# Inverting the softmax sums after their transpose instead of before it, with a new order of the steps in the attention loop

**Trace summary.** One profiled execution on the slowest core, in us unless ns is written; L12 is line 12 of the kernel. 1 busy time (PEld: TensorE's weight loads), 2 busy tenths in 40 slices (PEclk: granted clock), 3 DMA queues, 4 the chain that ended last, 5 costly groups with the idle time before them and its releaser, 6 DMA issues.

```text
span 1019.0 us, 21204 instructions
## 1 busy us (share of the span) xinstructions
PE 977.6 (96%) x7008; PEld 918.5 (90%) x7008; DVE 632.1 (62%) x1234; ACT 536.9 (53%) x1280; POOL 299.3 (29%) x291
## 2 busy tenths in 40 slices
PE   4999999999999889999999999999999999999997
PEld 3888888888888789999999997879999999999997
DVE  6999999999999889876678763553122221221220
ACT  4999999999999854444444443542112121131120
POOL 6777777777777241000000001350000000000000
PEclk9999999999999989999999999999999999999999
DMA  4232332322221010000000001310000000000000
GB/s 104 77 81 74 96 85 75 81 74 58 58 56 37 20 62 1 1 0 0 0 0 0 0 0 62 124 62 1 21 5 24 1 23 23 0 23 23 0 23 23
DMA packets 72958, 37.71 MB, mean 37 GB/s; under 512 B 63168, under 2 KB 64224, under 8 KB 72928
## 3 DMA queue, kind: packets, MB, share of 16 engines
q1 hardware_dynamic: 72640, 37.00, 13.1%
q10 hardware_dynamic: 288, 0.33, 0.1%
HBM read 32.51 MB, written 4.80 MB: 37 GB/s over the span
## 4 chain that ended last, share of the span: by engine, by line
PE 74%; DVE 12%; issue 9%; ACT 4%; DVEq 1%; DMA 0%; SPq 0%; ACTq 0%
PE psum L645 20%; PE psum L647 19%; PE psum L646 19%; PE psum L633 5%; PE psum L595 4%; PE psum L613 3%; DVE pT_lo L1084 3%; DVE neg_max L1067 3%; DVE inverted L1090 1%; DVE kT_lo L1051 1%; PE psum L733 1%; PE psum L809 1%; PE psum L584 1%; ACT o_lo L867 1%; DVE qT L1040 1%
## 5 line engine op out<-in xcount | busy, mean ns | idle before, releaser
L1016 ACT ACTIVATE h_hi<-psum 128x288 fp32r<-128x288 f32 x96 | 39.5, 411 | 245.8 <-PE psum L647 245.8
L613 PE MATMUL psum<-ident,probs 128*128 128x128 f32 x800 | 125.3, 278 | 7.1 <-DVE pT_lo L1084 5.4
L1067 DVE TENSOR_REDUCE neg_max<-psum 128x1 f32<-128x576 f32 (+1 forms) x160 | 120.0, 750 | 4.6 <-PE psum L595 2.8
L1259 DVE SCALAR_TENSOR_TENSOR h_lo<-psum,h_hi 128x288 fp32r<-128x288 f32 x96 | 43.9, 457 | 125.8 <-ACT h_hi L1016 125.8
L847 ACT ACTIVATE probs<-psum,neg_max 128x576 f32<-128x576 f32 (+1 forms) x160 | 118.2, 739 | 5.1 <-DVE neg_max L1067 3.5
L613 PEld LDWEIGHTS psum<-ident,probs 128*128 128x128 f32 x800 | 94.1, 140 | 27.4 <-DVE pT_lo L1084 22.2
L645 PE MATMUL psum<-u_hi,wc_hi 128*128 128x288 f32 x384 | 114.3, 298 | 0.2 <-DVEq L1253 0.2
L645 PE MATMUL psum<-h_hi,wc_hi 128*128 128x288 f32 x384 | 113.7, 296 | 0.0
L646 PE MATMUL psum<-u_lo,wc_hi 128*128 128x288 f32 x384 | 113.3, 295 | 0.0
L646 PE MATMUL psum<-h_lo,wc_hi 128*128 128x288 f32 x384 | 113.3, 295 | 0.0
L647 PE MATMUL psum<-h_hi,wc_lo 128*128 128x288 f32 x384 | 112.9, 294 | 0.0
(11 more groups left out here) (131 smaller groups left out, 2777.1 us busy)
## 6 DMA issues: line engine op xcount, KB each, us to landing
stage_w<-in_moe_w_ch_dram SPq DMA_DIRECT2D x8, 768.0 KB, 4.5
rb<-sum_rows SPq DMA_DIRECT2D x32, 144.0 KB, 2.9
out_dram<-stage_out SPq DMA_DIRECT2D x8, 576.0 KB, 3.7
raw_qk<-in_q_dram SPq DMA_DIRECT2D x32, 128.0 KB, 2.2
raw_qk<-in_k_dram SPq DMA_DIRECT2D x32, 128.0 KB, 2.3
raw_v<-in_v_dram SPq DMA_DIRECT2D x32, 128.0 KB, 2.1
w_raw<-in_moe_w_k_dram SPq DMA_DIRECT2D x4, 512.0 KB, 3.6
w_raw<-in_moe_w_v_dram SPq DMA_DIRECT2D x4, 512.0 KB, 3.5
```

The costliest lines, as they stand in the source:

```text
L613: ins = t.transpose(bank[:, at:at + P], probs[i][:, tile, at_key:at_key + P], ident[:, :])
L1016: a.activation(h2_hi[:, f, :], psum[:, f % 4, 0:HALF], ACT.Relu).then_inc(h2_hi_ready, 1)
L1067: d_.tensor_reduce(neg_max[0:m, at:at + 1], score_banks[at][0:m, :, 0:HALF], AX.XY, ALU.max, negate=True).then_inc(maxed, 1)
L1259: d_.scalar_tensor_tensor(out=h2_lo[:, f, :], in0=psum[:, f % 4, 0:HALF], scalar=0.0, in1=h2_hi[:, f, :], op0=ALU.max, op1=ALU.subtract).t ...
```

**Old kernel.**

| | value |
|---|---|
| median of 3 runs | 1021.55 us |
| the profiled execution | 1021.0 us, span 1019.0 us |
| busy, share of the span | PE 96%, PEld 90%, DVE 62%, ACT 53%, POOL 29% |
| granted TensorE clock, mean | 0.996 |
| chain that ended last, by engine | PE 74%, DVE 12%, issue 9%, ACT 4% |
| the inversion's first step (line 1090) on that chain | 1% |

**Reference program.**

```python
q_rot, k_rot = (rotate(q), rotate(k))
scores = scale * np.matmul(q_rot, k_rot.transpose(0, 1, 3, 2))
scores = scores - np.max(scores, axis=-1, keepdims=True)
attn = np.exp(scores)
attn = attn / (np.sum(attn, axis=-1, keepdims=True) + 1e-09)
attn_out = np.matmul(attn, v)
# x = attn_out as (batch, seq, heads * dim)
# gated mixer:   k = relu(xk @ w_k); v = (k * k) @ w_v; x = sigmoid(xr @ w_r) * v
# token/channel: u = x + (relu(x.T @ w_tok1) @ w_tok2).T; out = u + relu(u @ w_ch1) @ w_ch2
```

**Change tried.** The sums are transposed as they are, copied out by ScalarE into o_lo, and then VectorE inverts them from there, as 5 partitions x 128 columns, into a tile of their own that the transfer reads. The inversion (I0) moves from the second place of VectorE's list to the last (in the closing slot: behind the first output step). The wait of ScalarE's copy for an earlier transfer goes; VectorE's inversion waits for an earlier transfer instead. The orders of the steps on all three engines are changed too: TensorE transposes two units before it scores the first tile, ScalarE takes the first exponential behind three steps of preparation and splits the values earlier, and VectorE takes two low parts before the second maximum and the last step of preparation behind the last maximum.

```diff
--- before.py
+++ after.py
@@ -62,13 +62,13 @@
 
 
 
-    ORDER = steps("S0 T0 T1 S1 T2 P0 V0 T3 V1 V2 S2 T4 T5 P1 S3 V3 T6 V4 T7 V5 S4 V6 V7")
-    ACT_ORDER = steps("H0 H1 E0 H2 P0 P1 P2 H3 E1 O0 H4 H5 P3 E2 H6 H7 E3 v0 O1 E4")
-    DVE_ORDER = steps("M0 I0 M1 L1 L2 P0 P1 L3 P2 M2 O0 L4 L5 M3 P3 L6 L7 M4 O1")
+    ORDER = steps("T0 T1 S0 P0 T2 S1 V0 T3 T4 V1 S2 V2 T5 S3 T6 P1 V3 T7 V4 S4 V5 V6 V7")
+    ACT_ORDER = steps("H0 H1 P0 H2 P1 P2 E0 H3 H4 E1 O0 H5 v0 E2 H6 H7 P3 E3 O1 E4")
+    DVE_ORDER = steps("M0 L1 L2 M1 P0 P1 L3 L4 P2 M2 O0 L5 M3 L6 L7 M4 P3 O1 I0")
 
     LAST_ORDER = steps("T0 T1 V0 V1 T2 T3 V2 T4 V3 K0 T5 V4 K1 T6 V5 K2 T7 V6 K3 V7")
     LAST_ACT_ORDER = steps("H0 H1 X0 H2 X1 H3 O0 X2 H4 X3 H5 X4 H6 X5 H7 X6 O1 X7")
-    LAST_DVE_ORDER = steps("I0 L0 L1 X0 L2 X1 L3 O0 X2 L4 X3 L5 X4 L6 X5 L7 X6 O1 X7")
+    LAST_DVE_ORDER = steps("L0 L1 X0 L2 X1 L3 O0 I0 X2 L4 X3 L5 X4 L6 X5 L7 X6 O1 X7")
 
 
 
@@ -168,8 +168,8 @@
         r = Region(RB, END)
         rb = r("rb", [P, S])
         neg_max = r("neg_max", [P, 2])
-        sums = r("sums", [P, 2, NT])
-        inverted = r("inverted", [P, 2, P])
+        sums = r("sums", [P, 2, P])
+        inverted = r("inverted", [P, P])
 
         r = Region(GATED_W, END)
         first_cos = r("first_cos", [P, 2, NT, D])
@@ -374,14 +374,14 @@
                 sp.dma_start(w1_raw[:, bass.ds(it * UNIT, UNIT)].rearrange("p (t n) -> p t n", t=tiles), src).then_inc(w1_in, 16)
 
             def sums_out(it, kk):
-                sp.wait_ge(o_lo_ready, upto(it, kk, 2, 1))
+                sp.wait_ge(sum_inv, upto(it, kk, 1, 1))
                 at = kk % 2 * D
                 sp.dma_start(sum_rows[bass.ds(it * 2 + kk, 1), :].rearrange("o (t p) -> t (o p)", p=P),
-                             o_lo[at:at + NT, SUMS:SUMS + P]).then_inc(sums_stored, 16)
+                             inverted[at:at + NT, :]).then_inc(sums_stored, 16)
 
             def sums_back(it, kk, first=False):
                 i = kk % 2
-                sp.wait_ge(sums_stored, it * 32 + (16 * kk + 32))
+                sp.wait_ge(sums_stored, it * 32 + (16 * kk + 16))
                 if i == 0 and not first:
                     sp.wait_ge(x_scaled, it + (kk // 2 + 1))
                 sp.dma_start(rb[i * D:i * D + D, :], sum_rows[bass.ds(it * 2 + kk, 1), 0:S].to_broadcast([D, S])).then_inc(rb_in, 16)
@@ -413,7 +413,6 @@
                     next_qk(it, 1)
                 sums_out(it, 0)
 
-            sp.sem_inc(sums_stored, 16)
             load_qk(0, 0)
             load_v(0, 0)
             load_qk(1, 1)
@@ -634,8 +633,8 @@
                 if n == 0:
                     ins.then_inc(v_used, 1)
                 if keys[-1] == FULL and s == 0:
-                    pe.wait_ge(sum_inv, upto(it, kk, 1, 1))
-                    ins = t.transpose(o_bank[:, SUMS:SUMS + P], inverted[:, i, :], ident[:, :])
+                    pe.wait_ge(expd, upto(it, kk, NT, NT))
+                    ins = t.transpose(o_bank[:, SUMS:SUMS + P], sums[:, i, :], ident[:, :])
                 if keys[-1] == FULL:
                     ins.then_inc(summed, 1)
 
@@ -847,7 +846,7 @@
                 a.activation(probs[i][0:m, tile, :].rearrange("p (x n) -> p x n", x=2),
                              score_banks[(NT * kk + tile) % 2][0:m, :, 0:HALF], ACT.Exp,
                              bias=neg_max[0:m, (NT * kk + tile) % 2:(NT * kk + tile) % 2 + 1],
-                             accum_out=sums[0:m, i, tile:tile + 1]).then_inc(expd, 1)
+                             accum_out=sums[0:m, i, D + tile:D + tile + 1]).then_inc(expd, 1)
 
             def hi_part(it, kk, n):
                 s, keys = UNITS[n]
@@ -860,8 +859,6 @@
                 a.activation(dst, bank, ACT.Copy).then_inc(turn_hi, 1)
 
             def copy_o_lo(it, i, kk, s):
-                if s == 0 and not (isinstance(it, int) and it * 2 + kk < 2):
-                    act.wait_ge(sums_stored, it * 32 + 16 * kk)
                 act.wait_ge(summed, upto(it, kk, 2, s + 1))
                 width = SUMS + P if s == 0 else SPAN[s][2]
                 a.activation(o_lo[i * D:i * D + D, 0:width], o_bank[D:P, 0:width], ACT.Copy).then_inc(o_lo_ready, 1)
@@ -948,7 +945,6 @@
                         mix2(*more, m)
 
             act.wait_ge(span_out, 2 * HEADS)
-            act.wait_ge(sums_stored, 16 * HEADS + 16)
             with act.Fori(0, B - 1) as b:
                 gated(b, 0, (b, 1))
                 gated(b, 1, (b, 2))
@@ -1083,13 +1079,15 @@
                     dst = pT_hi[s][0:TAIL, at, :]
                 d_.tensor_tensor(dst, bank, src, ALU.subtract).then_inc(turn_lo, 1)
 
-            def invert(it, i, kk):
-
-                dve.wait_ge(expd, upto(it, kk, NT, NT))
-                me = inverted[:, i, D:D + NT]
-                d_.tensor_scalar(me, sums[:, i, :], 1e-9, None, ALU.add).then_inc(sum_plus, 1)
+            def invert(it, i, kk, first):
+
+                me = slice(i * D, i * D + NT)
+                dve.wait_ge(o_lo_ready, upto(it, kk, 2, 1))
+                if not first:
+                    dve.wait_ge(sums_stored, it * 32 + (16 * kk - 16))
+                d_.tensor_scalar(inverted[me, :], o_lo[me, SUMS:SUMS + P], 1e-9, None, ALU.add).then_inc(sum_plus, 1)
                 dve.wait_ge(sum_plus, upto(it, kk, 1, 1))
-                d_.reciprocal(me, me).then_inc(sum_inv, 1)
+                d_.reciprocal(inverted[me, :], inverted[me, :]).then_inc(sum_inv, 1)
 
             def write_x(it, i, kk, s):
                 lo, _, width = SPAN[s]
@@ -1133,13 +1131,12 @@
                     elif what == "O" and weighing:
                         write_x(it, 1 - i, kk - 1, n)
                     elif what == "I" and weighing:
-                        invert(it, 1 - i, kk - 1)
+                        invert(it, 1 - i, kk - 1, isinstance(it, int) and it * 2 + kk < 3)
                     elif what == "P" and preparing:
                         prep(it, 1 - i, kk + 1, n)
 
             d_.memset(ident[:, :], 0.0)
             d_.memset(sums[:, :, :], 1.0)
-            d_.memset(inverted[:, :, :], 0.0)
             d_.memset(o_bank[:, SPAN[0][2]:SUMS], 0.0)
             for i in range(2):
```

**Predicted.** DVE was taken to bound the attention loop: 0.45 to 0.8 us more work per head eats its 0.61 us of room, so a head goes from 10.67 to about 10.9 us, +8 us over 32 heads: 1029 us, range 1014 to 1041.

**Outcome.** The kernel now needs 0.94% more time.

The kernel after took 1031.24 us (median of 4 runs, 1030.89 to 1031.88) beside 1021.49 us for the kernel before: a ratio of 1.0094, 95% interval 1.0076 to 1.0111, so 9.75 us slower. The profiled execution took 1033.29 us, span 1031.4 us; it is 2 us above the median and 12.4 us longer in span than the profiled one of before, so differences read from the two traces are about a quarter larger than the 9.75 us.

The account below looks back on a forecast made before the run.

Parts of the forecast that it names:

- The size of the reciprocal: Inversion at the end of VectorE's slot: columns set its cost, estimated 0.96 us for 128 columns.
- DVE work: Attention loop, per head: 1.15 to 1.5 us replaces 0.70, so work grows by 0.45 to 0.8, to 10.5 to 10.9 us.
- the sum of +8 us: Attention: a head goes from 10.67 to about 10.9 us, which over 32 heads gives +8 us.
- DVE as the bound: Attention loop: VectorE has 0.61 us of room per head; 0.45 to 0.8 us more work makes it the bound.
- The way to a faster kernel that had been named: Longer inversion falls into DVE's idle time while PE turns first units; early waits vanish: 10.45 us per head, 1014 us; faster 0.22.
- The addition: Ahead of the late reciprocal: about 0.2 us undisturbed; spread up to 1.08 us, perhaps held by GpSimd's work.
- TensorE's wait for the low parts: PE's 0.73 us wait per head for low parts of turned probabilities, now before the second row maximum, counted as gain.
- the wait of 0.3 us per head for the o_lo copy: Part of DVE's room in each head: 0.3 us spent waiting for the o_lo copy, said to stay.
- the theory after the result: Made before the experiments: the longer reciprocal on a VectorE without room sets the attention loop; orders of steps add little.

**Why the prediction was right.**

The main cause: the inversion on 128 columns makes VectorE, which had 0.6 us of room per head, the bound of the attention loop. Its reciprocal takes 943 ns where the one on 5 columns takes 190, and with the reciprocal cut to 5 columns in the same place (which leaves the division out) the kernel took 1012.0 us, against 1031.2 with it and 1021.5 before. So the late place and the new orders together earn about 10 us, and the long reciprocal takes back about 19. The short operation on 128 columns beside it has next to no part in that: over the 32 heads it took 384 ns in the mean there and 381 in the kernel after.

The 10 us are themselves the sum of two large effects. The new orders alone, with the old inversion in its old place, cost 8 us (1030.3 us); the late place with the short reciprocal, under the same orders, brings 18 (1012.0 us). The reciprocal is not the only thing that could be taken away: without the addition ahead of it, the long reciprocal kept, the kernel took 1019.6 us, a little less than before. But the addition was there before too and took longer (a mean of 0.55 us over the 32 heads then, 0.38 now), so what the change added to VectorE's work is the reciprocal's 0.75 us.

- The forecast was 1029 us, within 1014 to 1041, and slower with a chance of 0.65; 1031.24 us was measured. The size of the reciprocal, estimated at 0.96 us from one of 5 columns (0.19 us) and one of 288 (1.95 us), came out at 0.943 us.
- DVE work was put at 10.5 to 10.9 us per head and is 10.69 us. A head was put at about 10.9 us and takes 11.06, with 10.66 before: 0.40 us more in the traces (0.30 by the medians, 9.75 us over 32 heads) for the 0.24 that made the sum of +8 us. The 0.37 us per head in which VectorE still stands idle had no term in the sum. Nor had what the orders cost and the late place brings (+8 and -18 us), so that 1029 lies 2 us from the measured time is partly luck, while the bound and the size of the work were foreseen.
- DVE as the bound was right and is shown by the dose: with the reciprocal made twice the kernel took 1067.6 us, 36.4 us more, no less than the 30 us of 32 reciprocals. In four kernels with the new orders and the late inversion (5-column reciprocal, no addition, as changed, reciprocal twice) VectorE's work per head, from its busy share between 180 and 340 us, was 9.93, 10.30, 10.69 and 11.78 us, and a head took 10.38, 10.63, 11.06 and 12.24: always the work and 0.33 to 0.46 us. Under the old orders before, it was the work and 0.61. The way to a faster kernel that had been named, that the inversion falls into a hole ahead of the first row maximum, was half true. With the old short inversion under the new orders VectorE stands still there for 0.55 us per head. The hole exists, but addition and reciprocal together take 1.35 us, and the first row maximum of a score that was done near 212.5 us began at 213.41.
- The addition was sized right (0.2 to 0.55 us expected, 404 ns at the median), but its weight was underrated. Without it the kernel after took 1019.6 us, 11.6 us less. That it waits for GpSimd was called possible; in the trace its end follows the end of a GpSimd operation, which had begun before it, within 0.1 us in all 14 heads between 180 and 340 us. Without the addition, the new inversion under the old orders went from 1081.1 to 1029.0 us. No run took GpSimd's work away, so that GpSimd holds it rests on the ends in the traces, and on the price of the addition, which was measured. The kernel before has the same pattern and its exception: of its 15 additions in 180 to 340 us, 14 ended 0.02 to 0.04 us behind GpSimd's multiplication by the cosines, and took 0.41 to 0.65 us. The last one started when GpSimd had nothing in flight (its step had ended at 332.54 us), and took 0.15:

```profile
331.67 0.87 POOL L496 TENSOR_TENSOR v_pair<-raw_v,v_pair 128x320 fp32r<-128x320 f32 x1 [1.53 <-ACT v_pair L873]
```

```profile
333.33 0.15 DVE L1090 TENSOR_SCALAR inverted<-sums 128x5 f32<-128x5 f32 x1
```

The Trainium skill, page SBUF — State Buffer, section Who interferes with whom, says that VectorE and GpSimd share a port pair as a lock, that a tensor_scalar can need it when it runs in a two-port mode, and that the one which comes second stands until the other's instruction is over. This case's traces agree (additions of 0.64 and 1.47 us that end 0.08 us behind GpSimd's), though they do not show the mode. By the same section tensor_reduce never contends on this chip, and the row maxima took 0.68 to 0.76 us in all 160 cases:

```profile
L1063 DVE TENSOR_REDUCE neg_max<-psum x160: 681/750/759, 15.6 to 364.3; 128x1 f32<-128x576 f32 x128, 64x1 f32<-64x576 f32 x32
```

- Two points were wrong. It was said that TensorE's wait for the low parts goes, since they come before the second maximum. It grew: weight loads waited 22.6 us in 160 for 11.0. It grew nearly as much with the new orders alone (21.3 us, old inversion kept), fell to 11.2 with the late reciprocal cut to 5 columns and rose to 34.0 with it made twice. So the new orders do not take this wait away, and in these kernels it follows how much VectorE has to do ahead of the low parts. And the wait of 0.3 us per head for the o_lo copy, said to stay, is gone: the waits of DVE list nothing there, with the new inversion or with the old one under the new orders, which put the last step of preparation ahead of that output step.
- That the order of steps is neutral by itself, the theory after the result, was wrong. The new orders with the old inversion took 1030.3 us, 8 us more than before. The new inversion under the old orders took 1081.1 us. Without the addition, the new inversion took 1029.0 us under the old orders and 1019.6 under the new ones. The parts don't add: the new orders open a hole at the slot's end, which suits a late inversion and costs with an early one, and they start GpSimd's work at another time, so that the late addition takes 0.40 us at the median and not 1.38. In the kernel with old orders and new inversion the granted clock was 0.97 in the loop, with TensorE waiting more than before; which part of its 60 us comes from the clock was not separated.

**What to carry to other kernels.**

On VectorE the number of columns set the price of the reciprocal here (0.19 us for 5, 0.94 for 128), so turning 128 x 5 numbers to 5 x 128 before a reciprocal multiplied its time by five, even though the count of numbers is the same; do the slow function in the layout with few columns. When an engine is nearly full (94% here), add up its work per round first, and then ask which hole the moved step falls into, since a step is free only up to the length of that hole (0.55 us here, for 1.35 us of work). Look at where short elementwise operations on VectorE end: when they end with GpSimd's, as the additions did here, their price is GpSimd's schedule and not their size, and leaving one out or moving it can be worth far more than its shortest time. And test new orders and a new operation apart: here the orders alone cost 8 us, the new inversion alone 59, and the two together 10.

**What the runs showed of the hardware.**

- The reciprocal cost about 6.2 ns for each column: 190 ns for 5, 943 for 128, 1953 for 288. The one on 128 columns ran on 5 partitions; a straight line through the other two, which ran on 128, gives 956 ns.
- The same addition, 5 x 128, took 0.20 us at its shortest and 1.57 at its longest, by when GpSimd's operation beside it ended; the reciprocal behind it took 940 to 945 ns every time, also where GpSimd worked beside it.
- One small addition in each head made 52 us of 1081 in one order of steps (a part of it perhaps by the clock, 0.97 with it and 1.00 without) and 11.6 us of 1031 in the other.
